# Recurrence operands of 40 instead of 64 columns, triangular products in four quadrants, and another order of the dense steps and of the start

### Which function is being tuned?

```python
for t in range(S):                       # B, H, S, D = 4, 8, 768, 40
    y[:, :, t] = np.einsum('bhd,bhde->bhe', rt, state)
    Sa = np.einsum('bhde,bhe->bhd', state, at)
    state_decay = state * wt[:, :, None, :] - np.einsum('bhd,bhe->bhde', Sa, bt)
    state = state_decay + np.einsum('bhd,bhe->bhde', vt, kt)
...
h = x @ w_in                             # 3072 x 320, 320 x 2048
g = np.maximum(0.01 * h, h)
x2 = g @ w_out                           # 2048 x 320
...
logits = x2 @ w_gate                     # 320 x 8
expert_idx = np.argmax(logits, axis=1)
...
h = np.maximum(xe @ w1[e], 0.0)          # the expert of each token
ye = h @ w2[e]
```

### Which lines change?

Products write each half of the output in a matmul of its own. Operands padded to 64 (`bks`, `u0`, `st`) are 40 wide, and features are addressed by `feats`. Two of the joins take blocks of 32. Dense steps 5 to 7 instead of 6 and 7 fall into the recurrence, and the joins stand one dense step earlier. `gate` comes after `turn_x`. At the start, TensorE, ScalarE and SyncE no longer wait for all constants, memsets change engines, the second `turn_b` goes to other banks, the second reciprocal and `spreads(1)` come later, and the loads of the dense weights are issued earlier.

```diff
+        feats = (slice(0, D), slice(HP, HP + D))
+        block32 = lambda half, z: slice(HP * half + 2 * SUB * z, HP * half + 2 * SUB * z + 2 * SUB)
+        product_bank = lambda p, ty: S1 if p else (S0, S1)[ty]
...
-        bks = sb("bks", [P, HB, HP])
+        bks = sb("bks", [P, HB, D])
-        u0 = sb("u0", [P, PR, HP])
-        st = sb("st", [P, PR, HP])
+        u0 = sb("u0", [P, PR, D])
+        st = sb("st", [P, PR, D])
...
         def _(sp):
-            sp.wait_ge(init, NINIT)
-            sp.wait_ge(zeroed, NZERO)
...
-                for j in range(4):
+                for j in (1, 3, 0, 2):
...
         def _(pe):
-            pe.wait_ge(init, NINIT)
-            pe.wait_ge(zeroed, NZERO)
+            pe.wait_ge(pads, NPAD)
...
-                turn(two_of(bk), S1, ty, t3_made)
+                turn(two_of(bk), S1 if p else (HH, OO)[ty], ty, t3_made)
...
             def products(p, ty):
...
-                        for o in range(2):
-                            mm = nc.tensor.matmul(ps[:, S1 + o, q * C:q * C + C],
-                                                  bkT[halves[o], pr, :], aT[halves[o], pr, :],
-                                                  start=True, stop=True)
+                        for u in range(2):
+                            for o in range(2):
+                                mm = nc.tensor.matmul(ps[halves[u], product_bank(p, ty) + o, q * C:q * C + C],
+                                                      bkT[halves[o], pr, u * C:u * C + C], aT[halves[o], pr, :],
+                                                      start=True, stop=True)
...
             def join_y1(p):
-                pe.wait_ge(w_loaded, NLOAD * 16 * (p + 1))
+                pe.wait_ge(ti_loaded, NTURNED * 16 * (p + 1))
...
             def state(n):
-                    mm = nc.tensor.matmul(ps[halves[o], S0 + ty, (pr % 8) * HP:(pr % 8) * HP + D],
+                    mm = nc.tensor.matmul(ps[feats[o], S0 + ty, (pr % 8) * HP:(pr % 8) * HP + D],
                                           bks[:, head(ty, si, q2, o), :], rv[:, head(ty, si, q2, o), 0:D],
...
             def turn_state(n):
-                    mm = nc.tensor.matmul(ps[halves[o], S1 + ty, (pr % 8) * HP:(pr % 8) * HP + D], st[halves[o], pr, :],
-                                          ident[halves[o], HP * o:HP * o + D], start=True, stop=True)
+                    mm = nc.tensor.matmul(ps[feats[o], S1 + ty, (pr % 8) * HP:(pr % 8) * HP + D], st[feats[o], pr, :],
+                                          ident[feats[o], feats[o]], start=True, stop=True)
...
                 right_side(n)
                 if dense:
-                    up(pe, m, 6)
+                    up(pe, m, 5)
...
                 if dense:
-                    down(pe, m, 5)
+                    down(pe, m, 4)
...
                 apply_turned(n)
                 if dense:
-                    up(pe, m, 7)
+                    up(pe, m, 6)
+                    down(pe, m, 5)
                 if more:
                     products(p, 0)
                 state(n)
+                if dense:
+                    up(pe, m, 7)
                 if more:
                     products(p, 1)
                 scores(n, 0)
+                if dense:
+                    down(pe, m, 6)
                 scores(n, 1)
                 if dense:
-                    down(pe, m, 6)
+                    down(pe, m, 7)
                 outputs(n)
-                if dense:
-                    down(pe, m, 7)
...
                     up(pe, n, 1)
                     down(pe, n, 0)
                     up(pe, n, 2)
+                    join_y1(p)
                     down(pe, n, 1)
+                    join_t32(p)
                     up(pe, n, 3)
-                    join_y1(p)
+                    join_x32(p)
                     down(pe, n, 2)
-                    join_t32(p)
+                    join_y2(p)
                     up(pe, n, 4)
-                    join_x32(p)
+                    join_x64(p)
                     down(pe, n, 3)
-                    join_y2(p)
-                    up(pe, n, 5)
-                    join_x64(p)
-                    down(pe, n, 4)
...
             scan(0)
             rec(0, 0)
-            rec(0, 1)
             a_in(0)
             b_in(0, 0)
+            rec(0, 1)
             b_in(0, 1)
+            dve.wait_ge(init, NINIT)
             l_in(0, 0)
```

More of the change, by code:

```diff
@@ L137, in fused @@
         init, zeroed, padded = sem("init"), sem("zeroed"), sem("padded")
+        pads, ti_loaded = sem("pads"), sem("ti_loaded")
         win_in, wout_in, gate_in, w_high, w_split = (sem("win_in"), sem("wout_in"), sem("gate_in"), sem("w_high"),
@@ L144, in fused @@
                                                                   sem("x2T_out"), sem("lg_made"), sem("lg_out"))
-        NINIT, NZERO = 21, 8
-        NLOAD = 14
+        NINIT, NPAD, NZERO = 22, 4, 5
+        NLOAD, NTURNED = 8, 6
         NS = NF // 2
@@ L294, in from_blocks @@
                     sp.wait_ge(w_loaded, NLOAD * 16 * p)
+                    sp.wait_ge(ti_loaded, NTURNED * 16 * p)
+                else:
+                    sp.wait_ge(init, NINIT)
                 sp.dma_start(wd_dram.rearrange("j y q s t -> (j y q) (s t)"),
@@ L349, in _ @@
             load_r(0)
[L350 to L356, removed]
-            make(nc.gpsimd.memset(lw[:], 0.0))
-            make(nc.gpsimd.memset(mask[:], 1.0))
+            make(nc.gpsimd.memset(mask[:], 1.0))
+            for half in halves:
+                make(nc.gpsimd.affine_select(out=mask[half], in_=mask[half], compare_op=ALU.is_gt, fill=0.0, base=0,
+                                             pattern=[[1, C]], channel_multiplier=-1))
+            make(nc.gpsimd.memset(lw[:], 0.0))
+            make(nc.gpsimd.affine_select(out=lw[:], in_=lw[:], compare_op=ALU.not_equal, fill=1.0, base=0,
+                                         pattern=[[-1, SUB], [1, SUB]], channel_multiplier=0))
+            make(nc.gpsimd.memset(sign[:], 1.0))
+            make(nc.gpsimd.memset(sign[0:C, 0:1], -1.0))
+            make(nc.gpsimd.memset(sign[C:P, 1:2], -1.0))
             make(nc.gpsimd.memset(mask16[:], 0.0))
@@ L361, in _ @@
                 make(nc.gpsimd.memset(mask16[32 * q:32 * q + 32, q % 2, :], 1.0))
[L362 to L369, removed]
             for q in range(4):
                 m16 = mask16[32 * q:32 * q + 32]
-                ins = nc.gpsimd.affine_select(out=m16, in_=m16, compare_op=ALU.is_ge, fill=0.0, base=-SUB,
-                                              pattern=[[0, 2], [0, SUB]], channel_multiplier=1)
-            make(ins)
+                make(nc.gpsimd.affine_select(out=m16, in_=m16, compare_op=ALU.is_ge, fill=0.0, base=-SUB,
+                                             pattern=[[0, 2], [0, SUB]], channel_multiplier=1))
+            for cleared in (wi, xf, ti, t32, y1):
+                make(nc.gpsimd.memset(cleared[:], 0.0))
             assert m[0] == NINIT
@@ L382, in _ @@
             pool.wait_ge(w_loaded, NLOAD * 16)
+            pool.wait_ge(ti_loaded, NTURNED * 16)
             load_b(1)
@@ L393, in _ @@
                     pool.wait_ge(w_loaded, NLOAD * 16 * (p + 1))
+                    pool.wait_ge(ti_loaded, NTURNED * 16 * (p + 1))
                     load_b(n + 2)
@@ L442, in products @@
                     pe.wait_ge(a_out, p + 1)
-                    pe.wait_ge(bkT_out, 2 * p + 2)
-                else:
+                pe.wait_ge(bkT_out, 2 * p + (2 if p else 1 + ty))
+                if p and ty:
                     pe.wait_ge(lt_out, 2 * p + 1)
@@ L495, in join_t32 @@
                 pe.wait_ge(y1_out, p + 1)
+                pe.wait_ge(w_loaded, NLOAD * 16 * (p + 1))
                 for ty, si, q2, o in BY_SI_TY:
@@ L498, in join_t32 @@
                     x = solved(ty, q2, o)
-                    mm = nc.tensor.matmul(ps[halves[ty], S0 + si, at:at + SUB], wi[halves[si], x, :],
-                                          y1[halves[si], x, 0:SUB], start=True, stop=True)
+                    mm = nc.tensor.matmul(ps[block32(ty, 0), S0 + si, at:at + SUB], wi[block32(si, 0), x, 0:2 * SUB],
+                                          y1[block32(si, 0), x, 0:SUB], start=True, stop=True)
                 mm.then_inc(t32_made, 1)
@@ L516, in join_y2 @@
                     at = (4 * o + q2) * 2 * SUB
-                    top = slice(HP * ty, HP * ty + 2 * SUB)
-                    mm = nc.tensor.matmul(ps[halves[si], S0 + ty, at:at + 2 * SUB], lt[top, ty, o, 2 * q2 + si, :],
-                                          t32[top, 8 * o + 2 * q2 + si, :], start=True, stop=True)
+                    mm = nc.tensor.matmul(ps[block32(si, 1), S0 + ty, at:at + 2 * SUB],
+                                          lt[block32(ty, 0), ty, o, 2 * q2 + si, 2 * SUB:C],
+                                          t32[block32(ty, 0), 8 * o + 2 * q2 + si, :], start=True, stop=True)
                 mm.then_inc(y2_made, 1)
```

(83 more changed lines are left out.)

23 lines of the change are left out of this document (6 added, 17 removed).

### What does the profiler show before the change?

How to read it: one execution, slowest core, us unless ns; L and a number is a source line. 1 busy time by engine, 2 the same in 40 slices (tenths; PEclk the granted TensorE clock), 3 DMA queues, 4 the chain that set the end, 5 groups by cost and what they waited for, 6 DMA issues and landing times. The chain is left out here.

```text
span 1307.0 us, 41092 instructions
## 1 busy us (share of the span) xinstructions
PE 1192.8 (91%) x18545; PEld 896.3 (69%) x18545; DVE 631.3 (48%) x995; ACT 323.8 (25%) x492; POOL 199.6 (15%) x226
## 2 busy tenths in 40 slices
PE   1549999999999999999999999999946999999996
PEld 1448888888888888888888888887734444444443
DVE  4547546565645546564646455432133444434441
ACT  1103222131313122131313131121101334333331
POOL 5001111110101111110201110000001232222321
PEclk9958999999999999999999999999875999999998
DMA  5154323140222323230313222210856011010110
GB/s 80 29 118 111 58 41 57 26 68 11 57 38 49 50 41 57 41 57 16 65 23 54 43 41 38 41 17 13 299 151 225 22 32 34 31 32 31 36 29 5
DMA packets 107091, 74.02 MB, mean 57 GB/s; under 512 B 76446, under 2 KB 96929, under 8 KB 106658
## 3 DMA queue, kind: packets, MB, share of 16 engines
q0 software_dynamic: 11136, 32.13, 13.8%
q1 hardware_dynamic: 72418, 32.79, 9.6%
q10 hardware_dynamic: 23360, 6.44, 2.3%
HBM read 58.73 MB, written 13.24 MB: 55 GB/s over the span
## 5 line engine op out<-in xcount | busy, mean ns | idle before, releaser
L209 PE MATMUL cps<-wout,hT 128*128 128x320 f32 x768 | 232.3, 445 | 0.3 <-issue 0.3
L209 PEld LDWEIGHTS cps<-wout,hT 128*128 128x128 f32 x768 | 138.4, 190 | 53.2 <-issue 0.6
L260 DVE SCALAR_TENSOR_TENSOR hT<-hT 128x512 f32<-128x512 f32 x96 | 65.6, 684 | 180.5 <-ACT hT L236 180.5
L236 ACT COPY hT<-cps 128x512 f32<-128x512 f32 x96 | 56.3, 586 | 297.4 <-PE cps L197 297.4
L1671 PE MATMUL ey_ps<-w,ehT 128*64 x448 | 126.9, 437 | 2.1 <-DVE ew2b L1756 2.1
L1673 PE MATMUL ey_ps<-ew2b,ehT 128*64 128x320 f32 x448 | 126.9, 437 | 0.0
L193 PE MATMUL cps<-xT_high,win_high 128*128 128x256 f32 x384 | 122.5, 319 | 2.8 <-PEq L1075 2.2
L193 PE MATMUL cps<-xT_high,win_low 128*128 128x256 f32 x384 | 108.7, 283 | 0.0
L193 PE MATMUL cps<-xT_low,win_high 128*128 128x256 f32 x384 | 108.6, 283 | 0.0
L1671 PEld LDWEIGHTS ey_ps<-w,ehT 128*64 128x64 f32 x448 | 61.9, 138 | 67.9 <-issue 19.4
L1648 PE MATMUL eh_ps<-w,exT 128*64 x224 | 103.5, 605 | 0.0
(11 more groups left out here) (217 smaller groups left out, 2143.6 us busy)
## 6 DMA issues: line engine op xcount, KB each, us to landing
w<-in_moe_w SPq DMA_DIRECT2D x8, 1280.0 KB, 14.1
w<-in_moe_w SPq DMA_DIRECT2D x8, 1024.0 KB, 12.4
wa<-in_w POOLq DMA_DIRECT2D x12, 320.0 KB, 7.7
wa<-in_a POOLq DMA_DIRECT2D x12, 320.0 KB, 8.0
bk<-in_b POOLq DMA_DIRECT2D x24, 160.0 KB, 4.6
bk<-in_k POOLq DMA_DIRECT2D x24, 160.0 KB, 5.0
rv<-in_r POOLq DMA_DIRECT2D x24, 160.0 KB, 4.8
rv<-in_v POOLq DMA_DIRECT2D x24, 160.0 KB, 4.8
```

Of the source, the lines that this page charges most:

```text
L209: mm = nc.tensor.matmul(ps[:, OO + s, 0:DM], hT[:, i % 2, h, s * P:s * P + P], wout[:, 2 * i + h, :], start=(i == 0 and h == 0), stop=(i = ...
L236: nc.scalar.copy(hT[:, i % 2], ps[:, HH:HH + 2, 0:2 * P]).then_inc(h_raw, 1)
L260: nc.vector.scalar_tensor_tensor(out=hT[:, i % 2], in0=h, scalar=SLOPE, in1=h, op0=ALU.mult, op1=ALU.max).then_inc(hT_out, 1)
```

### What were the times without the change?

| what | value |
|---|---|
| time, median of 3 runs | 1304.53 us (1304.0 to 1308.86) |
| the profiled execution: its time, its span | 1308.7 us, 1307.0 us |
| PE busy over the span | 1192.8 us (91%), 18545 matmuls |
| DVE, ACT, POOL busy | 631.3 us (48%), 323.8 us (25%), 199.6 us (15%) |
| 0 to 21 us: PE busy | 0.00 us of 21.00 |
| 21 to 98 us (up to the first chunk's recurrence): PE busy, granted clock | 39.55 us of 77.00, 0.78 |
| 98 to 130 us: PE busy, granted clock | 28.95 us of 32.00, 0.89 |
| 130 to 930 us (the chunks with a dense layer): PE busy, granted clock | 788.30 us of 800.00, 0.99 |
| one RECIPROCAL of 128x512 on DVE (line 889) | 3.339 us |

### What happened to the run time?

New time over old: 0.9607, so faster.

The changed kernel takes 1254.59 us (median of 4 runs, 1251.76 to 1259.05) against 1304.49 us before. The ratio is 0.9607, with a 95% interval of 0.9582 to 0.9632, so about 50 us less. A second set of runs, beside later kernels, gave 1252.43 us and 0.9599 (0.9576 to 0.9622).

A forecast was written before the change was run, and what follows sets the result against it. TensorE was taken to bound the chunks, and latency the start. From 1304.5 us, 23 us in 11 chunks and 13 us at the start were subtracted, giving 1268 us, between 1253 and 1284.

The forecast's parts named there:

- Less work on TensorE: In each chunk, two calls of products save 1.6 us, and state and the turn of the state together 1.1 us.
- The other narrow operands bring nothing: Narrow operands other than those of products, state and its turn already run in four quadrants, so they save nothing.
- A new wait of 0.7 us before `join_y1`: In each chunk, join_y1 moves ahead of a down and an up, some 4.5 us, and waits 0.7 us for its data.
- A new order of TensorE's work brings little: From 130 to 930 us TensorE is busy for 788 of 800, so reordering its work there gains little.
- Net 2.1 us per chunk: Gain per chunk after the new wait, with small waits covered by the spread steps: about 2.1 us, 23 us in 11 chunks.
- The start: Before the chunks TensorE is bound by latency; an earlier start, more overlap and a shorter join wait together save 13 us.
- the 8 forecast: At the kernel's start TensorE needs only w and a, which land near 13 us, so 8 us go.
- the 5.5 forecast: From scan to first stored block, a later reciprocal and two banks overlap the turn, first products and their wait: about 5.5 us.
- The 1 us: At the join of the start, which now waits for ti alone: 1 us saved.
- The 2 us charged for `spreads(1)`: In chunk 0, spreads(1) now stands ahead of y_in and costs 2 us.

### Why was the prediction right in sign and short in size?

**The main cause.** Two gains of about equal size make up the outcome: the first chunk reaches its recurrence 26.4 us earlier (93.1 and 66.7 us), and each of the following eleven chunks takes 2.06 us less (793.7 and 771.0 us in all). TensorE bounds these chunks. It has about 3.7 us less work in each, and was busy in them for 752.6 instead of 784.5 us, while its idle time grew from 9.2 to 18.4 us. The forecast was 1268 us, 1253 to 1284. The 1254.59 us measured lie at its low end, 1.6 us inside.

**Less work on TensorE: right.** Products were to save 1.6 us per chunk and saved 1.7. `state` and the turn of the state were to save 1.1 and saved 1.3: loading 40 instead of 64 columns took a call of `state` from 1.99 to 1.36 us. On the kernel before, the operands alone gave 22 us by the times (ratio 0.9834), and in the trace of the fastest of four executions 21.6 us in the eleven chunks and 4.9 us ahead of them. The Trainium skill, "TensorE: Matmul & The Clock Gate", section "LDWEIGHTS (loading the stationary operand)", says that the time of a weight load grows with its columns, about P/1.2 ns, and not with its rows. The trace agrees if the two column halves, which take turns in `state`, load side by side: 0.63 us less for 32 matmuls in each half is 19.7 ns for 24 columns, 0.82 ns per column. No run tests whether they do.

**"The other narrow operands bring nothing": wrong.** The joins were passed over because they already ran in four quadrants. But `join_t32` and `join_y2`, with weights of 64*64 and 32*64 before and of 32*32 after, went from 1.05 to 0.66 and from 1.06 to 0.69 us, 0.76 us per chunk. So 1.1 us for 64 small matmuls is no floor.

**A new wait of 0.7 us before `join_y1`: right.** It was 7.0 us in all, 0.64 per chunk.

**"A new order of TensorE's work brings little": missed, by an amount that the runs leave open.** With the dense steps, the gate and the joins of the changed kernel put back into the old order, it took 1269.54 us (ratio 0.9726 against 0.9607): about 15 us more by the times, 4 to 9 by the spans of the traces. The other way round, the smaller operands alone on the kernel before made the eleven chunks 21.6 us shorter, against 22.7 and 26.4 in two executions of the changed kernel, so on that path the order brought 1 to 5 us in the traces, and by an estimate from the times and the earlier start 8 to 10. In the traces the smaller operands brought most of the chunks' gain without the new order. What the step missed is that less work uncovers idle time that the old profile doesn't have. In the old order with the smaller operands, stalls with nothing to wait for took 10.5 us of the eleven chunks with the operands alone, and 11.3 us in the changed kernel with its order put back, against 0.3 us before; in the new order they took 6.9. They ended 1.2 to 1.9 us after a 16 KB block of TensorE's instructions had landed, in all 81 cases of eight traces, so it most likely had run out of instructions. Waits for the masked products were 2.6 us before and 2.1 and 4.1 us in these two. In the new order they were gone, at the price of 7.0 us ahead of `join_y1`.

**Net 2.1 us per chunk: right number by luck, from other parts.** The work saved was 3.7 us, not 2.7. The wait for `ti` took 0.64. The stalls without anything to wait for, which the forecast didn't have, took another 0.6. The granted clock, left out too, took some of the rest: it fell to 0.5, that is to 1.2 GHz, seven times in one execution of the changed kernel between 120 and 830 us and three times in another, and never between 130 and 830 us before. With three falls the eleven chunks took 3.7 us less than with seven. The new order is not their cause alone, as both runs of the old order with the smaller operands had three. In the profile with seven, two falls came behind a wait of 1.6 to 1.8 us and five in the turns and the gate behind `outputs`. The Trainium skill, "TensorE: Matmul & The Clock Gate", section "What's actually happening", says that the clock knows only full and half rate, and the rows agree: 1.00, 0.50, and mixtures where a window holds both. What decides whether a fall comes stayed open: moving two dense steps back into that stretch gave two falls, too close to three.

**The start, 13 us forecast, 26.4 measured: the term that was mis-sized.** Its terms, 8, 5.5, 1 and less 2, add to 12.5, which was rounded up. The parts, as the lead of the changed kernel's trace grows:

- TensorE's first matmul moved from 21.0 to 11.6 us, 9.4 instead of the 8 forecast. ScalarE then reached the scan another 0.7 us sooner, its table load now done ahead of the wait. With TensorE made to wait for all constants again, the first recurrence began 9.4 us later and the time was 1269.12 us.
- From the scan to the load of `la`, 7.3 us. Up to the first store of `lt`, 6.0 instead of the 5.5 forecast. Another 1.3 from there to the load: the second half of `lt` was begun 2.2 instead of 5.0 us after the first, and the eight stores took 5.08 instead of 6.71 us. No run takes these changes apart.
- From the load of `la`, over the inversion, to `join_y1`, 5.4 us instead of 1, all of it behind the inversion. The 1 us counted only the issue of the last blocks. Before, the last block of `wi` landed 5.9 us after its issue (2.0 us at the median), while 2.5 MB of dense weights were being loaded. With the weights late again in the changed kernel, `join_y1` kept its lead, but `join_t32` waited 3.1 us for blocks and `right_side` came 4.7 us later after the inversion. So the finer wait alone is not enough; whether the early weights alone are was not run.
- From `join_y1` to `right_side`, 3.6 us, forecast as nothing. The joins ran at the half clock there, and in blocks of 32 `join_t32` took 1.05 instead of 1.91 us. A stall of 1.7 us inside `join_x32` was gone, which had ended 1.65 us after a block of instructions landed.
- The 2 us charged for `spreads(1)` were not paid: TensorE waited for the first output of that chunk (`yn`) 1.4 us before and 1.0 us after.

### What carries over to other kernels?

When a bounding engine gets less work, list what each of its waits would be with the shorter times; the slack seen before the change was partly made by the work taken away. Count its instructions too: many short matmuls in a row can leave TensorE without instructions, which shows as idle time inside a call with no releaser. Long matmuls placed between them may give the fetch time to catch up. In a start that is bound by latency, follow the chain row by row to its end: a load that lands late while other loads are in flight shows as issue-to-landing well above the median of its kind.

### What did the runs show of the hardware?

- 64 matmuls with weights of 32*32 and 16 or 32 columns took 0.66 and 0.69 us from start to next start, 10.3 and 10.8 ns each. With weights of 64*64 and 32*64 the same calls took 1.05 and 1.06 us, 16.4 and 16.6 ns each, with as many columns to stream.
- The granted clock of a kernel that is the same in every instruction fell seven times in one execution and three times in another (13.7 and 5.1 us of full clock lost between 120 and 830 us).
- TensorE's instructions came in blocks of 16 KB, 149 before and 155 after with 1536 more instructions. All 81 stalls of 0.15 us or more that had no releaser, in eight traces before 900 us, ended 1.2 to 1.9 us after such a block had landed. Per eleven chunks they took 0.3 us before, 6.9 and 7.6 in two executions of the changed kernel, 10.5 with the operands alone, and 2.7 with two dense steps moved back.
- While 2.5 MB of dense weights were loaded during the first solve, TensorE stood still inside a call: 1.7 us in `join_x32` before, 1.95 us in `join_y2` with the operands alone and 1.99 us there with the weights late. With the loads issued earlier it didn't in these calls.
